# Fewer dependent VectorE operations in the routing, expert loops written out with the loads of the first ahead of its turn, and blank matmuls ahead of the second head's maximum

### What does this kernel compute?

```python
# layer 1
do_compute = (x @ w_skip) > 0
xc = x[do_compute]
logits = xc @ w_gate
e_idx = np.argmax(logits, axis=1)
probs = softmax(logits)
gate_w = probs[np.arange(len(xc)), e_idx]
for e in range(E):
    mask = e_idx == e
    y[mask] = gate_w[mask, None] * (np.maximum(xc[mask] @ w1[e], 0.0) @ w2[e])
out[do_compute] = xc + y
# layer 2, on all tokens
eom = 1.0 / (1.0 + np.exp(-(x @ w_output_gate)))
for e in range(E):
    mask = e_idx == e
    ye = np.maximum(x[mask] @ w1[e], 0.0) @ w2[e]
    out[mask] = gate_w[mask, None] * eom[mask, e, None] * ye
```

### What was edited?

- Routing: the best expert is found from the shifted logits, compare and tie-break weight in one operation; the mask is written in bf16 at once (layer 1 multiplies the skip condition in by the same operation), and no float copy of it is kept. The skip offset becomes a ninth column of the sum over experts. The tile number and the row come by rounding in float: adding 3 * 2^29 rounds the slot to a multiple of 128, and the difference is compared with negative column numbers, where before there were a conversion to integers, a shift and an and.
- Order on VectorE: the integer table is made after the row masks and not before them; the sums for the gate factors (and, in layer 2, the choice of the output gate's logit) stand after the token lists.
- Loops: the eight experts are written out on every engine (before: a loop of three passes over two experts, and then two written out). TensorE reads the first expert's two table entries ahead of `turn_x(0)` and its five blanks, not behind them.
- Attention: `turn_m(1)` waits for its bank, runs four blank matmuls into it, and then waits for the maximum.

```diff
--- before.py
+++ after.py
@@ -18,6 +18,8 @@
 N_EXPERTS = 8
 NO_TILE = 1 << 10
 NO_TOKEN = 1 << 11
+
+TO_TILES = P * 3 << 22
 N_TOKENS = 1536
 
 RING = 4
@@ -213,7 +215,7 @@
             rest_count[h, kt] = 1 + sum(rest_by_dve(*o) == rest_by_dve(h, kt) for o in rest_count)
 
 
-    WARM_START, WARM_CEN, WARM_ASSIGN, WARM_SECOND, WARM_MASKS, WARM_MAX, WARM_SCORES, WARM_TURNED = 16, 5, 3, 4, 3, 3, 3, 4
+    WARM_START, WARM_CEN, WARM_ASSIGN, WARM_SECOND, WARM_MASKS, WARM_MAX, WARM_SCORES, WARM_TURNED, WARM_MAXIMUM = 16, 5, 3, 4, 3, 3, 3, 4, 4
 
     def wait(eng, s, value):
         if not isinstance(value, int) or value > 0:
@@ -732,9 +734,13 @@
             def turn_m(h):
                 if not live(h):
                     return
-                pe.wait_ge(max_steps, MAX_STEPS * h + MAX_STEPS)
                 b, _ = use("m", h)
                 bank_free(pe, "m", h)
+                if h == 1:
+
+                    for _ in range(WARM_MAXIMUM):
+                        nc.tensor.matmul(turn[b][:], blank[:, 0:P], blank[:], start=True, stop=True)
+                pe.wait_ge(max_steps, MAX_STEPS * h + MAX_STEPS)
                 for t in range(T):
                     ins = nc.tensor.transpose(turn_h[b][0:M_PARTS, t * P:(t + 1) * P], mparts[:, t, :], ident_b[:])
                 ins.then_inc(turned[b], 1)
@@ -964,11 +970,12 @@
     lgs = sb("gate_logits", [P, NM, G], F32)
     eq = sb("gate_best", [P, NM, E], F32)
     eqw = sb("gate_best_first", [P, NM, E], F32)
-    one_hot = sb("expert_one_hot", [P, NM, E], F32)
+    best = sb("expert_best", [P, NM, E], F32)
+
+    slots = sb("expert_slots", [P, NM, E + 1], F32)
     one_hot_b = sb("expert_one_hot_b", [P, NM, E], BF16)
     z = sb("gate_shifted", [P, NM, E], F32)
     st = sb("route_stats", [P, 12, NM], F32)
-    rank_i = sb("rank_in_expert", [P, 3, NM], I32)
     count = sb("expert_count", [P, 4, E], F32)
     over = sb("over", [P, E, thr.shape[1]], F32)
     before = sb("tiles_before", [P, E, E], F32)
@@ -1058,26 +1065,21 @@
             return ring[:, g % RING, :]
         return ring[:].rearrange("p s r -> p (s r)")[:, bass.ds((g % RING) * DM, DM)]
 
-    def tiles(eng, body, before=None, after=None):
+    def tiles(eng, body, before=None, after=None, lead=None):
 
         eng.wait_ge(table_done, 1)
-        def expert(pair, par):
-            e = 2 * pair + par
-            at_e = bass.ds(e, 1) if not isinstance(e, int) else slice(e, e + 1)
-            n = eng.value_load(table[0:1, 0, at_e], min_val=1, max_val=NM)
-            base = eng.value_load(table[0:1, 1, at_e], min_val=0, max_val=NT_MAX - 1)
+        for e in range(E):
+            pair, par = divmod(e, 2)
+            n = eng.value_load(table[0:1, 0, e:e + 1], min_val=1, max_val=NM)
+            base = eng.value_load(table[0:1, 1, e:e + 1], min_val=0, max_val=NT_MAX - 1)
+            if e == 0 and lead is not None:
+                lead()
             if before is not None:
                 before(e, pair, par)
             with eng.Fori(0, n) as j:
                 body(nc.s_assert_within(base + j, 0, NT_MAX - 1, skip_runtime_bounds_check_because="all tiles are at most NT_MAX"), pair, par)
             if after is not None:
                 after(e, pair, par)
-
-        with eng.Fori(0, E // 2 - 1) as pair:
-            for par in range(2):
-                expert(pair, par)
-        for par in range(2):
-            expert(E // 2 - 1, par)
 
     def x_group(dma, b, g):
 
@@ -1156,27 +1158,21 @@
             gate = lgs[:, :, gate_at:gate_at + E]
             link(nc.vector.tensor_reduce(st[:, 0, :], gate, AX.X, ALU.max))
             nc.vector.tensor_tensor(z[:], gate, bc(st[:, 0, :]), ALU.subtract).then_inc(shifted, 1)
-            link(nc.vector.tensor_tensor(one_hot[:], gate, bc(st[:, 0, :]), ALU.is_equal))
-
-            link(nc.vector.tensor_tensor(eqw[:], one_hot[:], tie[:, 0:E].unsqueeze(1).to_broadcast([P, NM, E]), ALU.mult))
+            dve.wait_ge(shifted, 1)
+            link(nc.vector.scalar_tensor_tensor(out=eqw[:], in0=z[:], scalar=0.0, in1=tie[:, 0:E].unsqueeze(1).to_broadcast([P, NM, E]),
+                                                op0=ALU.is_equal, op1=ALU.mult))
             link(nc.vector.tensor_reduce(st[:, 1, :], eqw[:], AX.X, ALU.max))
-            link(nc.vector.tensor_tensor(one_hot[:], eqw[:], bc(st[:, 1, :]), ALU.is_equal))
             if first:
-                link(nc.vector.tensor_scalar(st[:, 2, :], lgs[:, :, 0:1].rearrange("p m o -> p (m o)"), 0.0, None, ALU.is_gt))
-                link(nc.vector.tensor_tensor(one_hot[:], one_hot[:], bc(st[:, 2, :]), ALU.mult))
-            nc.vector.tensor_copy(one_hot_b[:], one_hot[:]).then_inc(mask_done, 1)
+                link(nc.vector.tensor_tensor(best[:], eqw[:], bc(st[:, 1, :]), ALU.is_equal))
+                nc.vector.scalar_tensor_tensor(out=one_hot_b[:], in0=lgs[:, :, 0:1].to_broadcast([P, NM, E]), scalar=0.0, in1=best[:],
+                                               op0=ALU.is_gt, op1=ALU.mult).then_inc(mask_done, 1)
+            else:
+                nc.vector.tensor_tensor(one_hot_b[:], eqw[:], bc(st[:, 1, :]), ALU.is_equal).then_inc(mask_done, 1)
 
 
             if first:
 
-                link(nc.vector.tensor_scalar(st[:, 11, :], st[:, 2, :], -float(P * NO_TILE), float(P * NO_TILE), ALU.mult, ALU.add))
-            else:
-                link(nc.vector.tensor_tensor(eqw[:], one_hot[:], lgs[:, :, E:2 * E], ALU.mult))
-                link(nc.vector.tensor_reduce(st[:, 5, :], eqw[:], AX.X, ALU.add))
-                dve.sem_inc(sel_done, 1)
-            dve.wait_ge(exp_done, 1)
-            link(nc.vector.tensor_reduce(st[:, 3, :], eq[:], AX.X, ALU.add))
-            link(nc.vector.tensor_scalar_add(st[:, 4, :], st[:, 3, :], 1e-9))
+                link(nc.vector.tensor_scalar(slots[:, :, E:E + 1], lgs[:, :, 0:1], 0.0, float(P * NO_TILE), ALU.is_le, ALU.mult))
 
 
             K = thr.shape[1]
@@ -1192,29 +1188,37 @@
             dve.wait_ge(ranked, 1)
             link(nc.vector.scalar_tensor_tensor(out=eqw[:], in0=count[:, 3, :].unsqueeze(1).to_broadcast([P, NM, E]), scalar=float(P),
                                                 in1=rank_ps, op0=ALU.mult, op1=ALU.add))
-            link(nc.vector.tensor_tensor(eqw[:], eqw[:], one_hot[:], ALU.mult))
-            link(nc.vector.tensor_reduce(st[:, 9, :], eqw[:], AX.X, ALU.add))
-            if first:
-                link(nc.vector.tensor_tensor(st[:, 9, :], st[:, 9, :], st[:, 11, :], ALU.add))
-            link(nc.vector.tensor_copy(rank_i[:, 0, :], st[:, 9, :]))
-            link(nc.vector.tensor_scalar(rank_i[:, 2, :], rank_i[:, 0, :], 7, None, ALU.logical_shift_right))
-            nc.vector.tensor_scalar(rank_i[:, 1, :], rank_i[:, 0, :], P - 1, None, ALU.bitwise_and).then_inc(row_known, 1)
+            some = slice(0, E + 1 if first else E)
+            link(nc.vector.tensor_tensor(slots[:, :, 0:E], eqw[:], one_hot_b[:], ALU.mult))
+            link(nc.vector.tensor_reduce(st[:, 9, :], slots[:, :, some], AX.X, ALU.add))
+
+            link(nc.vector.tensor_scalar(st[:, 11, :], st[:, 9, :], 0.5 - P / 2, float(TO_TILES), ALU.add, ALU.add))
+            nc.vector.scalar_tensor_tensor(out=st[:, 2, :], in0=st[:, 11, :], scalar=float(TO_TILES), in1=st[:, 9, :],
+                                           op0=ALU.subtract, op1=ALU.subtract).then_inc(row_known, 1)
             wide = lambda a: a.unsqueeze(2).to_broadcast([P, NM, NT_COLS])
-            link(nc.vector.tensor_tensor(tile_hot[:], wide(rank_i[:, 2, :]), tile_no[:].unsqueeze(1).to_broadcast([P, NM, NT_COLS]), ALU.is_equal))
+            link(nc.vector.tensor_tensor(tile_hot[:], wide(st[:, 11, :]), tile_no[:].unsqueeze(1).to_broadcast([P, NM, NT_COLS]), ALU.is_equal))
             nc.vector.tensor_tensor(tile_tok[:], tile_hot[:], wide(tok_no[:]), ALU.mult).then_inc(toks_hot, 1)
+
+            dve.wait_ge(row_known, 1)
+            for m in range(0, NM, HM):
+                nc.vector.tensor_tensor(row_hot[:, m:m + HM, :], st[:, 2, m:m + HM].unsqueeze(2).to_broadcast([P, HM, P]),
+                                        cols[:].unsqueeze(1).to_broadcast([P, HM, P]), ALU.is_equal).then_inc(rows_hot, 1)
             link(nc.vector.tensor_scalar_add(count[:, 2, :], count[:, 1, :], 1.0))
             link(nc.vector.tensor_copy(table[:], count[:, 2:4, :]))
             dve.sem_inc(table_done, 1)
-            dve.wait_ge(row_known, 1)
-            for m in range(0, NM, HM):
-                nc.vector.tensor_tensor(row_hot[:, m:m + HM, :], rank_i[:, 1, m:m + HM].unsqueeze(2).to_broadcast([P, HM, P]),
-                                        cols[:].unsqueeze(1).to_broadcast([P, HM, P]), ALU.is_equal).then_inc(rows_hot, 1)
 
 
             dve.wait_ge(toks_turned, 1)
             nc.vector.tensor_scalar(read_tok[:], tok_ps, float(NO_TOKEN), float(n_tok - 1), ALU.add, ALU.min).then_inc(to_read, 1)
             nc.vector.tensor_scalar(send_tok[:], tok_ps, float(NO_TOKEN), None, ALU.add).then_inc(to_send, 1)
 
```

(22 more changed lines are left out.)

### Where does the old version spend its time?

How to read it: one execution, slowest core, us unless ns; L and a number is a source line. 1 busy time by engine, 2 the same in 40 slices (tenths; PEclk the granted TensorE clock), 3 DMA queues, 4 the chain that set the end, 5 groups by cost and what they waited for, 6 DMA issues and landing times.

```text
span 686.4 us, 15791 instructions
## 1 busy us (share of the span) xinstructions
PE 658.4 (96%) x5939; PEld 564.5 (82%) x5949; DVE 409.9 (60%) x859; ACT 337.0 (49%) x507; POOL 295.2 (43%) x287
## 2 busy tenths in 40 slices
PE   8989999999999989899999999989999999999995
PEld 5569889888888876479998998547999999999894
DVE  7878888788888857755454635375245254443421
ACT  4568999999999886331334312232213213231200
POOL 4357999989999871021221322002132132122121
PEclk9999999999999999999999999999999999999999
DMA  9301231111220439748489964654545654941000
GB/s 279 94 2 47 55 86 49 47 48 48 60 82 25 143 129 334 280 131 310 160 301 349 349 241 142 233 208 130 192 160 173 248 174 172 372 176 51 19 31 32
DMA packets 45988, 105.77 MB, mean 154 GB/s; under 512 B 5459, under 2 KB 11603, under 8 KB 45936
## 3 DMA queue, kind: packets, MB, share of 16 engines
q1 hardware_dynamic: 38464, 87.65, 36.8%
q0 software_dynamic: 4544, 12.70, 5.8%
q10 hardware_dynamic: 2928, 4.72, 2.0%
HBM read 87.64 MB, written 13.11 MB: 147 GB/s over the span
## 4 chain that ended last, share of the span: by engine, by line
PE 53%; DVE 3%; DMA 2%; issue 1%; ACT 0%; POOL 0%; POOLq 0%; ACTq 0%; DVEq 0%
PE hT_ps_layer L1381 27%; PE y_ps_layer L1394 7%; PE y_ps_layer L1398 7%; PE y_ps_layer L1401 7%; PE x_turn_layer L1368 2%; DMA x<-x_mid 1%; PE hT_ps_layer L1310 1%; PE hT_ps_layer L1308 1%; PE x_turn_layer L1298 1%; DVE row_one_hot_layer L1210 1%; DMA x_tile_layer<-x_src,token_to_read_layer 1%; PE hT_ps_layer L1323 1%; DMA x_mid<-y_out_layer,y_token_layer 0%; PE count_ps_layer L1298 0%; PE rank_ps_layer L1298 0%
## 5 line engine op out<-in xcount | busy, mean ns | idle before, releaser
L1381 PEld LDWEIGHTS hT_ps_layer<-xT_layer,w 128*128 128x128 f32 x1664 | 189.6, 192 | 3.8 <-DVE xT_layer L1243 1.7
L1381 PE MATMUL hT_ps_layer<-xT_layer,w 128*128 128x128 f32 x1664 | 190.2, 275 | 0.8 <-issue 0.8
L438 POOL TENSOR_TENSOR probs_lo<-probs,probs_hi 128x768 f16<-128x768 f32 x89 | 146.1, 1649 | 33.0 <-ACT probs_hi L353 30.4
L1132 ACT ACTIVATE hT_hi_layer<-hT_ps_layer 128x512 fp32r<-128x512 f32 x52 | 31.1, 597 | 239.2 <-PE hT_ps_layer L1381 239.2
L565 DVE TENSOR_REDUCE max_halves<-turn 128x1 f32<-128x384 f32 x180 | 94.7, 553 | 31.8 <-PE turn L729 30.2
L1270 DVE SCALAR_TENSOR_TENSOR hT_lo_layer<-hT_ps_layer,hT_hi_layer 128x512 fp32r<-128x512 f32 x52 | 34.6, 689 | 88.0 <-ACT hT_hi_layer L1132 77.0
L345 ACT ACTIVATE probs<-scores 128x768 f32<-128x768 f32 x96 | 79.9, 832 | 11.3 <-PE scores L753 10.3
L1445 POOL DMA_INDIRECT out_dram<-y_out_layer,y_token_layer x16 | 19.7, 1234 | 147.1 <-DVE y_out_layer L1281 147.1
L353 ACT ACTIVATE probs_hi<-scores 128x768 f16<-128x768 f32 x96 | 80.2, 836 | 1.2 <-PE pv L777 0.9
L1127 ACT ACTIVATE w_hi<-w 128x1024 fp32r<-128x1024 f32 x64 | 62.4, 1047 | 26.6 <-issue 26.6
L1250 DVE TENSOR_TENSOR w_lo<-w,w_hi 128x1024 fp32r<-128x1024 f32 x64 | 74.0, 1219 | 0.0
(11 more groups left out here) (227 smaller groups left out, 1087.5 us busy)
## 6 DMA issues: line engine op xcount, KB each, us to landing
w<-in_moe_w_dram SPq DMA_DIRECT2D x32, 2048.0 KB, 11.2
w<-in_v_dram ACTq DMA_DIRECT2D x4, 768.0 KB, 7.1
qk_raw<-in_q_dram SPq DMA_DIRECT2D x16, 192.0 KB, 3.2
qk_raw<-in_k_dram SPq DMA_DIRECT2D x16, 192.0 KB, 3.5
qB<-qA SPq DMA_DIRECT2D x16, 192.0 KB, 2.7
kB<-kA SPq DMA_DIRECT2D x16, 192.0 KB, 3.1
x_src<-x SPq DMA_DIRECT2D x2, 1536.0 KB, 17.0
x_mid<-x SPq DMA_DIRECT2D x2, 1536.0 KB, 18.3
```

Of the source, the lines that this page charges most:

```text
L438: nc.gpsimd.tensor_tensor(p_lo[slot][:], probs[slot][:], p_hi[slot][:], ALU.subtract).then_inc(p_lo_pool, 1)
L1381: t = nc.tensor.matmul(hp[n][:, i * P:(i + 1) * P], W1[par][:, c, f * P:(f + 1) * P], xT[:, c, :], start=(c == 0), stop=(c == CD - 1))
```

### How long did it take before?

| | |
|---|---|
| median of 3 runs | 691.06 us (688.37 to 692.18) |
| the profiled execution | 688.13 us, span 686.4 us |
| PE busy | 658.4 us, 96% |
| DVE busy | 409.9 us, 60% |
| ACT busy | 337.0 us, 49% |
| POOL busy | 295.2 us, 43% |

### Faster or slower?

The edit saved 0.54% of the run time.

The kernel after takes 686.66 us (median of 10 runs, 685.76 to 688.07) against 690.85 us for the kernel before in the runs beside it: ratio 0.9946, 95% interval 0.9935 to 0.9958. In a later comparison on one chip the same kernel took 687.29 us against 690.02 us (0.9960, 0.9943 to 0.9977). The profiled execution of the kernel after took 687.14 us with a span of 685.4 us, so between the two profiled executions only 1.0 us of span shows. The rest has to be looked for in what the profiled executions do not share with the median ones.

A forecast was written before the change was run, and what follows sets the result against it. VectorE's chain was taken to bound the routing stages and TensorE the rest. Layer 1's 1.9 us and layer 2's 0.5 us, 2.4 us off 691.06, gave 688.7; the prediction was 688.6 us, between 685.2 and 691.4.

The forecast's parts named there:

- attention's blanks: Wait for the second head's maximum: blanks fit into a 2 us wait with PE busy 0.41 at full clock, changing nothing.
- Layer 1's routing: Shorter VectorE chain starts the 3.60 us gather 1.3 to 1.4 us sooner; early table reading gives 0.5; together 1.9 us.
- Layer 2's routing: List 1.4 us sooner, but TensorE waits for gate parts; 0.3 us left plus 0.2 by early reading: 0.5 us.
- a condition that it kept out of the sum: Only if runs near 691 us lose clock in the wait holding attention's blanks would these give 1 to 3 us.
- The loops: Experts written out: no visible gain, as TensorE already goes from tile to tile without a gap.
- The fear that written-out code would be fetched at a cost: Strongest way to slower: fetches costing tenths of a microsecond at 14 expert changes, plus blanks outlasting their wait: 695 us; slower 0.07.

### Why the prediction held, and which steps of it did not

The forecast was 688.6 us (685.2 to 691.4), and 686.66 us was measured, inside the range. The sum behind it was 2.4 us, and 4.2 us came (2.7 us in the second comparison). A gain of over 0.5%, as the first comparison gave (ratio 0.9946), had been given 0.38, less than the 0.55 for one within 0.5%, where the second lies (0.9960). The range held because it was wide, and not because the sum was complete: the step that failed set attention's blanks at nothing, and they were worth some 2 us.

The measured gain has two main causes. The first is a shorter path through the two routing stages. With a full clock these are 3.25 us shorter (2.28 us in layer 1 and 0.97 us in layer 2); less 0.65 us by which the tiles as a whole became slower and 0.1 us elsewhere, 2.5 us are left. This figure is put together from single traces. The second is TensorE's clock in attention: with everything else changed, four blanks alone moved the median from 689.34 to 687.29 us. Without them the new routing and loops together were worth only 0.7 us of median (ratio 0.9989, 0.9970 to 1.0007), less than the 2.5 us of the traces; layer 2's clock takes part of it back, and the rest lies within that interval, which reaches from 2.1 us faster to 0.5 us slower. How much of the gain belongs to each cause is therefore known only to a microsecond or two. The same four blanks added to the old kernel moved its median by 0.75 us only (0.9970 to 1.0000).

- **Layer 1's routing: right, one term short.** Forecast was a gather 1.3 to 1.4 us sooner and 0.5 us for reading the table ahead of the turn, 1.9 us together. The token list came 1.52 us and the first turn 1.48 us sooner, and the first tile's 64 matmuls ended 2.28 us sooner. What was missed is 0.27 us: with the table read early those matmuls also run at the pace of all later ones, 7.14 us instead of 7.41 us. With the new routing alone this stage was 1.58 us shorter, with the loops and early reads alone 0.79 us, and 1.58 + 0.79 is 2.37. That everything followed the gather was in part luck. The gate matmuls stand ahead of the turn in this layer too, behind the sums that were moved down, and they came only 1.05 us sooner where the gather started 1.51 us sooner. TensorE came to the turn at 294.01 us, just as the gather landed (290.33 us and 3.6 us to land): a gather still sooner would have gained next to nothing.

- **Layer 2's routing: right in mechanism, too small in both terms, and eaten by its own side effect.** It was forecast that the list comes 1.4 us sooner, that TensorE waits for the gate parts nonetheless, as sums of 1.1 us were moved ahead of them, and that 0.3 us and, by reading the table early, 0.2 us are left. The list came 1.65 us sooner. At a full clock the stage was 0.97 us shorter (33.04 against 34.01 us, in all three traces of the new order in which the clock stayed up): 0.46 us by the gate parts and 0.51 us behind them, where 0.24 us of issue went and the first 64 matmuls took 7.14 instead of 7.41 us. The early reading was not needed for that: with the new routing alone, where the table is still read behind the blanks, the stage took 33.04 us too. With the loops and early reads alone it was 0.24 us shorter. But moving the sums down stretched TensorE's wait from 1.23 to 2.47 us. In the profiled execution the clock fell at its end, and the 12 gate matmuls and 6 blanks on the critical path took 1.47 us more, so the stage was 0.49 us longer than before. The prediction asked whether blanks outlast a wait, and never whether the wait had become longer than they are. The clock falls here in the old order too, in three traces of four, but there it falls on the eight blanks in front of the gate parts: in the old kernel with four blanks added in attention these eight took 3.56 instead of 1.89 us, and the gate matmuls started only 0.25 us later, counted from the stage's last turn that waited for a load. The whole stage took 34.03 us there against 34.01 us with a full clock, as the 0.24 us of issue ahead of the first matmul was gone, so the fall cost the stage nothing.

- **Attention's blanks: the step that failed.** The prediction read a clock of 1.00 around 42 to 44 us in the one profiled execution, called the blanks without effect there, and left 1 to 3 us to a condition that it kept out of the sum. The condition held in many runs, and the blanks were worth 2.05 us. In three of five traces without the blanks (the routing alone, the loops alone, the kernel before with arrays moved) the clock was at its lower level from about 45 to 51.5 us, and the routing of layer 1 began at 270.92 to 271.01 us, against 268.41 to 269.68 us in the six traces with a full clock there, some 2 us later; with the blanks it fell in one trace of five, at 46 us, and for half as long. The plain runs say the same with more of them: with the new routing and loops but without the blanks, 7 of 12 runs had a mean clock of 0.992 or lower, and with the blanks none of 20. A hint had been in the times: the profiled execution took 688.13 us and the median was 691.06 us, and the fastest of three 688.37 us. Subtracting a sum from the median, while reading the clock from an execution near the fastest, mixed two different things.

- **The loops: right that nothing came at the changes of expert.** Tiles followed each other with the loops written out alone as before, 13.18 and 13.08 us. The fear that written-out code would be fetched at a cost was not borne out: no gap showed on TensorE, and the instruction queues' traffic grew from 0.71 to 0.84 MB.

- **Not foreseen: arrays that moved.** The new routing drops two arrays and adds two, and so everything behind them lies elsewhere in SBUF. Layer 2's tiles went from 13.08 to 13.18 us (1.6 us over the layer), and layer 1's from about 13.18 to 13.08 us (0.95 us). With the old places given back to the new kernel, the paces were 13.18 us in layer 1 and 13.08 us in layer 2 again; with the new places given to the old kernel, layer 2 went to 13.18 us.

A rough sum of the parts, an estimate: 2.5 us at a full clock, plus 2.05 us by the blanks, less what layer 2's clock takes back, 1.5 to 1.7 us in the three traces where it fell. With a loss of 1.5 us in half of the executions that is 3.8 us, between the two measured gains. How often either fall happens was counted on few traces, so the shares stay rough. The fastest runs agree with the first part: 685.76 us after and 687.98 us before, 2.2 us apart.

### What carries over to other kernels?

Work that is moved off a chain must be placed, not only removed: ask which wait it lengthens on another engine, and whether the blanks in that wait are still as long as it is. Compare the profiled execution's time with the median before subtracting anything; if it is near the fastest run, the trace may hide what the typical run loses, and TensorE's waits are where to look: here the clock fell around the end of waits of 1.1 to 2.5 us. When arrays are added or dropped, compare the pace of untouched stages before crediting or blaming the instructions.

### What did the runs show of the hardware that I had not expected?

- The clock falls after quite short waits, but not each time. TensorE waited 1.59 us for a maximum, and 0.9 to 1.5 us after the wait had ended the clock went to 0.50 for some 7 us, in three of the five traces without blanks in that wait; a pair of matmuls went from 0.51 to 0.84 us. After a wait of 2.5 us in layer 2 it fell in three of five. The Trainium skill's page "TensorE: Matmul & The Clock Gate", section "What's actually happening", tells of a monitor that sets the array's clock by its activity to 2.4 GHz or to half of it; the traces agree, with a PEclk of 0.50 in the window from 46 to 50 us.
- A fall costs only what it falls on. On blanks ahead of a wait for VectorE, eight blanks went from 1.89 to 3.56 us, the next step started 0.25 us later and the stage took 34.03 instead of 34.01 us; on work in the chain it cost 1.47 us.
- Where arrays lie in SBUF sets the pace of matmuls with 512 columns on operands in fp32r: four into `y_ps` took 0.92 or 0.93 us (tiles of 13.08 or 13.18 us), steadily over a whole layer, at a full clock, while the f32 matmuls with 128 columns (7.14 us for 64) did not change. In layer 2 this held in both directions when only arrays were moved. Which array it is, and what about its address, was not tried and stays open.
- In layer 1 both the places and the form of the loops play a part: with the new places and the old loops tiles of 13.08 and 13.18 us alternated, with new places and new loops nearly all took 13.08 us. Why is open too.
